# Sending 1/|p|^2 to tokens instead of p's inverse, and a reordered tail of the first MoE

### What is the reference?

```python
# attention, per batch (4) and head (8), over 768 tokens, head size 48
scale = minimum(mag, 0.999) / (mag + 1e-6);  a = (a_re, a_im) * scale     # complex decay
S = a_t * S + k_t v_t^T          # complex state, 48 x 48
y_t = q_t . Re(S)
# first MoE: x = y as 3072 tokens x 384
h = x @ w_in                     # 384 x 2048
g = where(h >= 1, h, where(h <= -1, 0, (h + 1)**2 / 4));  x2 = g @ w_out
# second MoE: 8 experts, d_ff 1024, gate by 8 Sinkhorn rounds
out += P[:, e:e+1] * (maximum(x2 @ w1[e], 0) @ w2[e])
```

### Which lines change?

The inverse is no longer formed. Only the reciprocal r of |p|^2 goes to tokens, by three transposes, and k is multiplied there first by r (`kr`), then by the two parts of p, whose transposes stay in PSUM. The banks of the steps behind are renamed to match. In the tail the split of x2 goes ahead of the tile's own split, the preparation of w1 goes one or two tiles later, and the first product of the second MoE goes ahead of the last `mm_out`. `ysum` gets two columns.

```diff
@@ GpSimd
-            def pre_inv(u):
-                pool.wait_ge(r_done, u + 1)
-                pool.wait_ge(i_there, 2 * u)
-                pool.tensor_tensor(pinv[:], p[:], rr[:].unsqueeze(1).to_broadcast([128, 2, KT, 128]), ALU.mult)\
-                    .then_inc(pinv_done, 1)
...
-                if 2 <= u + 1 < UNITS:
-                    pre_inv(u + 1)
@@ ScalarE
-                if u:
-                    act.wait_ge(floor_done, u)
-                act.activation(sq[:, 1], yr_u[:], ACT.Square, scale=2.0 ** -22, accum_out=ysum[:]).then_inc(ysq_done, 1)
+                if u > 1:
+                    act.wait_ge(floor_done, u - 1)
+                act.activation(sq[:, 1], yr_u[:], ACT.Square, scale=2.0 ** -22, accum_out=ysum[:, u % 2:u % 2 + 1]).then_inc(ysq_done, 1)
...
             for m in range(-1, TILES):
                 t = (GROUPS - 1) * TILES + m
+                if m == 2:
+                    x2_hi(GROUPS - 2)
                 g_hi(t - 1)
                 g_sq(t)
                 if m == 2:
-                    x2_hi(GROUPS - 2)
-                if m == 1:
-                    for part in range(3):
-                        w1_hi(0, 0, 0, part)
+                    w1_hi(0, 0, 0, 0)
+                    w1_hi(0, 0, 0, 1)
+                if m == 3:
+                    w1_hi(0, 0, 0, 2)
@@ VectorE
-            def by_k(u, parts=(0, 1)):
+            def k_by_r(u):
+
+                bound(u)
                 dve.wait_ge(k_in, 16 * (u + 1))
-                for n in parts:
-                    if n == 0:
-                        bound(u)
-                    dve.wait_ge(i_there, 2 * u + n + 1)
-                    dve.scalar_tensor_tensor(kt[:, :, n], att[2 + n][:, 0:DM].rearrange("p (h d) -> p h d", h=H), -R_ONE,
-                                             kb[:].rearrange("p (h d) -> p h d", h=H), ALU.mult, ALU.mult)\
+                if u == 0:
+                    dve.wait_ge(mask_done, 1)
+                dve.scalar_tensor_tensor(kr[:], att[2][:, 0:DM], -R_HALF, kb[:], ALU.mult, ALU.mult).then_inc(kr_done, 1)
+
+            def by_k(u):
+                dve.wait_ge(kr_done, u + 1)
+                for n in range(2):
+                    dve.scalar_tensor_tensor(kt[:, :, n], att[n][:, 0:DM].rearrange("p (h d) -> p h d", h=H), R_HALF,
+                                             kr[:].rearrange("p (h d) -> p h d", h=H), ALU.mult, ALU.mult)\
                        .then_inc(k_mul, 1)
...
             def first_unit():
                 by_q(0)
                 p_inv(0)
-                first_inv(0)
                 scale_sum(2)
-                by_k(0, (0,))
+                k_by_r(0)
+                by_k(0)
                 final(1)
-                by_k(0, (1,))
                 p_sum(1)
                 scale(2)
                 masked(0)
                 p_inv(1)
-                first_inv(1)
...
                 by_q(1)
-                blocks(1, 1, 3)
+                blocks(1, 1, 2)
+                k_by_r(1)
                 by_k(1)
-                blocks(1, 3, NI)
+                blocks(1, 2, NI)
...
+                k_by_r(u)
                 by_k(u)
...
             for m in range(-1, TILES):
                 t = (GROUPS - 1) * TILES + m
-                g_lo(t - 1)
                 if m == 2:
                     x2_lo(GROUPS - 2)
+                g_lo(t - 1)
...
-                if m == 1:
+                if m == 2:
                     w1_sums(0, 0, 0)
-                if m == 2:
+                if m == 3:
                     w1_lo(0, 0)
@@ TensorE
-            def inverse_by_tokens(u):
-                pe.wait_ge(pinv_done, u + 1)
-                to_tokens(u, pinv, i_there, 2)
+            def r_by_tokens(u):
+
+                if u:
+                    pe.wait_ge(xl_done, u)
+                pe.wait_ge(last_done, u + 1)
+                pe.wait_ge(floor_done, u + 1)
+                pe.matmul(att[2][:, DM:DM + KT + 1], ones[:], r_last[:, u % 4], start=True, stop=True)
+                for kk in range(KT):
+                    mm = pe.transpose(att[2][:, kk * 128:(kk + 1) * 128], rr[:, kk], ident[:])
+                mm.then_inc(r_there, 1)
...
             def q_and_k(u):
                 pe.wait_ge(q_mul, 2 * u + 2)
+                if u:
+
+                    pe.wait_ge(state_done, u)
+                by_channels(qt, qt_there, 3, 0)
+                pe.wait_ge(kr_done, u + 1)
+                pe.wait_ge(bound_done, u + 1)
+                by_channels(qt, qt_there, 2, 1)
+                pe.wait_ge(k_mul, 2 * u + 2)
+                by_channels(kt, kt_there, 0, 0)
                 if u % 2 and u >= 5:
                     pe.wait_ge(lg_done, u // 2 - 1)
-                by_channels(qt, qt_there, 0)
-                pe.wait_ge(k_mul, 2 * u + 2)
-                pe.wait_ge(bound_done, u + 1)
-                by_channels(kt, kt_there, 2)
+                by_channels(kt, kt_there, 1, 1)
...
-                if u < 2:
-                    state_sum(u)
-                    y_sum(u)
-                else:
-                    y_sum(u)
-                    state_sum(u)
+                y_sum(u)
+                state_sum(u)
...
             mm_out(GROUPS * TILES - 2)
-            mm_out(GROUPS * TILES - 1)
...
+            pe.wait_ge(x2_in[0], 32)
+            pe.wait_ge(w1_low, 1)
+            product("p1_0", 0, 0, ((W_11, X_11),))
+            mm_out(GROUPS * TILES - 1)
...
-                product("p1_0", j, ps, ((W_11, X_11),))
+                if not zero:
+                    product("p1_0", j, ps, ((W_11, X_11),))
```

More of the change, by code:

```diff
@@ L61 @@
 R_MAX = 2.0 ** 80
-R_ONE = 2.0 ** 60
+R_ONE, R_HALF = 2.0 ** 60, 2.0 ** 30
 P2_MIN = 2.0 ** -93
@@ L127, in build @@
         yr = sb("yr", [128, KT, 128], F32, ab)
-        ysum = sb("ysum", [128, 1], F32, ab)
+        ysum = sb("ysum", [128, 2], F32, ab)
         an = sb("an", [128, 2, NI, BKJ], F32, ab)
@@ L136, in build @@
         rr = sb("rr", [128, KT, 128], F32, ab)
-        pinv = sb("pinv", [128, 2, KT, 128], F32, ab)
+        kr = sb("kr", [128, DM], F32, ab)
         qb = sb("qb", [128, DM], F32, ab)
@@ L151, in build @@
         prod = tmp2[:].rearrange("p r k t -> p (r k t)")[:, 0:4 * BKJ].rearrange("p (q r n) -> p q r n", q=2, r=2)
-        mask_rows = pinv[:, 0, 0]
+        mask_rows = kr[:, 0:128]
         def araw(u):
@@ L236, in build @@
         p_done, sq_p, m_done, ln_p, r0_done = (sem(n) for n in ("p_done", "sq_p", "m_done", "ln_p", "r0_done"))
-        r_step, r_done, pinv_done = sem("r_step"), sem("r_done"), sem("pinv_done")
+        r_step, r_done = sem("r_step"), sem("r_done")
         last_done, bound_done = sem("last_done"), sem("bound_done")
@@ L243, in build @@
         y_checked = sem("y_checked")
-        p_there, i_there, qt_there, kt_there = (sem(n) for n in ("p_there", "i_there", "qt_there", "kt_there"))
+        p_there, r_there, qt_there, kt_there = (sem(n) for n in ("p_there", "r_there", "qt_there", "kt_there"))
         s_there, y_there, st_there, x_there = (sem(n) for n in ("s_there", "y_there", "st_there", "x_there"))
-        q_mul, k_mul, at_done, state_done, xl_done = (sem(n) for n in ("q_mul", "k_mul", "at_done", "state_done", "xl_done"))
+        q_mul, kr_done, k_mul = sem("q_mul"), sem("kr_done"), sem("k_mul")
+        at_done, state_done, xl_done = sem("at_done"), sem("state_done"), sem("xl_done")
         qs_done, ks_done, y_done, xh_done = (sem(n) for n in ("qs_done", "ks_done", "y_done", "xh_done"))
@@ L333, in load_k @@
                 if u:
-                    sp.wait_ge(k_mul, 2 * u)
+                    sp.wait_ge(kr_done, u)
                 sp.dma_start(kb[:], permuted(k[u // B, u % B])).then_inc(k_in, 16)
@@ L654, in p_root @@
                 if u:
-                    act.wait_ge(pinv_done, u)
+                    act.wait_ge(r_there, u)
                     act.wait_ge(last_done, u)
@@ L661, in stacks @@
             def stacks(u, half):
-                there, done, dst = ((qt_there, qs_done, qs), (kt_there, ks_done, ks))[half]
+                there, done, dst, from_ = ((qt_there, qs_done, qs, (3, 2)), (kt_there, ks_done, ks, (0, 1)))[half]
                 for n in range(2):
@@ L665, in stacks @@
                     act.activation(dst[0:96, 4 * n:4 * n + 4],
-                                   att[2 * half + n][0:96, :].rearrange("p (h t) -> p h t", h=4), ACT.Copy)\
+                                   att[from_[n]][0:96, :].rearrange("p (h t) -> p h t", h=4), ACT.Copy)\
                        .then_inc(done, 1)
@@ L670, in y_out @@
                 act.wait_ge(y_there, u + 1)
-                act.activation(y, att[2][:, 0:DM], ACT.Copy).then_inc(y_done, 1)
+                act.activation(y, att[0][:, 0:DM], ACT.Copy).then_inc(y_done, 1)
             def x_hi(u):
@@ L909, in scale @@
                    .then_inc(scaling, 1)
-                dve.tensor_scalar(r_last[:, u % 4, KT:KT + 1], ysum[:], 2.0 ** 64, None, ALU.mult).then_inc(floor_done, 1)
```

(39 more changed lines are left out.)

### What did one profiled run look like?

The page is one execution under the profiler, slowest core; times in us unless marked ns, Lnnn a source line. Parts: engine busy times, 40 slices in busy tenths (PEclk is TensorE's granted clock), DMA queues, the critical chain, the costliest instruction groups (busy, mean ns, idle before and its releaser), DMA issues.

```text
span 2312.3 us, 38147 instructions
## 1 busy us (share of the span) xinstructions
PE 2228.5 (96%) x13735; PEld 2080.2 (90%) x13735; DVE 1736.3 (75%) x3033; ACT 1000.8 (43%) x1689; POOL 506.5 (22%) x332
## 2 busy tenths in 40 slices
PE   3799999999998989999999999999999999999999
PEld 2799999999998889999998899999998999999998
DVE  7888888888855777677777777777778777776775
ACT  3565666556555424333344333443334333344332
POOL 0000000000000333222332223322323223332222
PEclk9899999999999999999999999999999999999999
DMA  4211111111103121111011230111111211011111
GB/s 122 83 49 50 53 50 49 50 50 49 43 29 123 42 82 56 55 55 55 31 51 55 83 107 30 55 55 55 55 42 41 82 56 55 29 53 54 54 55 28
DMA packets 70726, 131.34 MB, mean 57 GB/s; under 512 B 5512, under 2 KB 36488, under 8 KB 70536
## 3 DMA queue, kind: packets, MB, share of 16 engines
q1 hardware_dynamic: 70536, 129.14, 17.2%
HBM read 114.96 MB, written 14.16 MB: 56 GB/s over the span
## 4 chain that ended last, share of the span: by engine, by line
PE 88%; DVE 8%; issue 1%; ACT 1%; DMA 0%; POOL 0%; SPq 0%; DVEq 0%; ACTq 0%
PE bank L1536 15%; PE bank L1537 15%; PE bank L1538 15%; PE bank L1701 11%; PE bank L1702 11%; PE bank L1703 11%; PE bank L1485 2%; PE bank L1504 2%; PE bank L1514 2%; PE bank L1513 2%; PE bank L1471 1%; PE bank L1523 1%; DVE tmp L923 1%; DVE u_s L1319 1%; DVE x_raw L1215 0%
## 5 line engine op out<-in xcount | busy, mean ns | idle before, releaser
L1701 PE MATMUL bank<-w_h,h_h 128*128 128x384 f32 x1536 | 516.0, 336 | 11.2 <-DVE acc L1345 6.8
L1703 PE MATMUL bank<-w_h,h_l 128*128 128x384 f32 x1536 | 514.1, 335 | 0.0
L1702 PE MATMUL bank<-w_l,h_h 128*128 128x384 f32 x1536 | 514.0, 335 | 0.0
L597 POOL TENSOR_TENSOR h_l<-u_s,h_h 128x512 fp32r<-128x512 f32 x192 | 245.1, 1298 | 974.8 <-ACT h_h L830 974.8
L1537 PE MATMUL bank<-x_l,w_h 128*128 128x512 f32 x1056 | 414.4, 392 | 0.0
L1536 PE MATMUL bank<-x_h,w_h 128*128 128x512 f32 x1056 | 414.2, 392 | 0.0
L1538 PE MATMUL bank<-x_h,w_l 128*128 128x512 f32 x1056 | 413.3, 391 | 0.0
L1345 DVE SCALAR_TENSOR_TENSOR acc<-bank,prob,acc 128x384 f32<-128x384 f32 x352 | 214.5, 612 | 174.2 <-PE bank L1703 171.5
L1701 PEld LDWEIGHTS bank<-w_h,h_h 128*128 128x128 f32 x1536 | 288.9, 188 | 17.2 <-DVE acc L1345 10.0
L1702 PEld LDWEIGHTS bank<-w_l,h_h 128*128 128x128 f32 x1536 | 288.9, 188 | 2.0
L1703 PEld LDWEIGHTS bank<-w_h,h_l 128*128 128x128 f32 x1536 | 288.8, 188 | 0.0
(11 more groups left out here) (176 smaller groups left out, 4133.6 us busy)
## 6 DMA issues: line engine op xcount, KB each, us to landing
stage<-w_ SPq DMA_DIRECT2D x48, 768.0 KB, 6.6
w_raw<-w_ SPq DMA_DIRECT2D x96, 384.0 KB, 3.6
qb<-q_in_ SPq DMA_DIRECT2D x24, 192.0 KB
kb<-k_in_ SPq DMA_DIRECT2D x24, 192.0 KB
vb<-v_in_ SPq DMA_DIRECT2D x24, 192.0 KB
x_hi<-x2h_s SPq DMA_DIRECT2D x36, 128.0 KB, 1.8
x_lo<-x2l_s SPq DMA_DIRECT2D x36, 128.0 KB, 1.8
x_h<-x_hi SPq DMA_DIRECT2D x3, 1536.0 KB, 10.4
```

Source lines behind the costliest of these rows:

```text
L597: pool.tensor_tensor(tiles_of(h_l, name), group_sum(name), tiles_of(h_h, name).bitcast(F32), ALU.subtract).then_inc(hl_done, 1)
L1701: pe.matmul(dst, h_h[:, f, t_], w2h[:, fw], start=n == 0, stop=False)
L1702: pe.matmul(dst, h_h[:, f, t_], w2l[:, fw], start=False, stop=False)
L1703: mm = pe.matmul(dst, h_l[:, f, t_], w2h[:, fw], start=False, stop=n == 3)
```

### What were the times without the change?

| what | value |
|---|---|
| time, median of 3 runs | 2314.96 us (2314.71 to 2316.58) |
| profiled execution | 2314.06 us, span 2312.3 us |
| TensorE matmul busy | 2228.5 us, 96% |
| VectorE busy | 1736.3 us, 75% |
| ScalarE busy | 1000.8 us, 43% |
| GpSimd busy | 506.5 us, 22% |
| the inverse on GpSimd, 22 times | mean 1.843 us of one |
| 0 to 90 us | TensorE busy 37.62 us, granted clock 0.83 |
| 90 to 700 us | TensorE busy 605.68 us, granted clock 1.00 |
| 700 to 760 us | TensorE busy 53.12 us, granted clock 0.91 |

### Faster or slower?

New time over old: 0.995, so faster.

The changed kernel takes 2303.75 us (median of 5 runs, 2301.86 to 2304.32) against 2314.92 us before (5 runs); the ratio is 0.995, 95% interval [0.9936, 0.9963]. That is 11.2 us faster, where 18.0 was forecast, and outside the range of 2291 to 2303. The profiled execution took 2304.32 us, its span is 2302.5 us.

The account below looks back on a forecast made before the run. TensorE was taken to bound the kernel where the change acts. Transposes 6.7, start 4.7, tail 3.7 + 3.0 + 0.7 made 18.8 us, less about 1 us for waits appearing elsewhere: 2297 us, range 2291 to 2303.

Parts of the forecast that it names:

- Start: 4.7 us: Units 0 to 2: two inversions become multiplies, about 3 us; unit 2 no longer waits for GpSimd's product, 1.7 us less.
- 6.7 us over units 2 to 23: TensorE in the attention units: three transposes fewer, each worth its issue interval, save about 0.30 us a unit.
- The extra product of k on VectorE: One more multiply of about 0.54 us a unit should stay hidden, leaving over 1 us before TensorE reads k.
- The tail, 7.4 us: Wait for x2's split shrinks from 4.7 to about 1 us; slow clock behind it returns up to 3 us; filled wait 0.7.
- The other side: Longer k chain holds TensorE up 1.2 us in each of 22 units, clock falls: 26 us lost, near 2323; slower 0.02.

### Why was the prediction too high in its gain?

The forecast was 2297 us, the outcome 2303.75. The main cause is the start. The change also exchanges two matrix products in units 0 and 1, y's before the state's, and this costs 7.9 us. Put back alone in the changed kernel, the kernel took 2295.83 us instead of 2303.75; exchanged alone in the kernel before, it took 2322.45 instead of 2314.67. In the old order the state's product, which needs no masked scores, runs while VectorE still makes the masks, and VectorE does not wait for it in these units. In the new order TensorE stands idle for 4.7 us, y's product then runs at half clock (pairs of matmuls 0.43 us apart instead of 0.22, granted clock 0.50), the state's product comes behind it, and VectorE, which sets the pace of the first units, waits 7.9 us for the state. The loss needs both, the state queued behind y and the slow clock. With the old order put back, most of y still ran at half clock in unit 0, and VectorE's wait fell to 1.1 us. With the order kept and extra matmuls without use in the gap, the clock stayed up in unit 0 (0.98 from 45 to 56 us), the wait fell to 2.8 us and the kernel took 2297.47 us, 6.3 us less.

- "Start: 4.7 us": this is the step that failed. It counted VectorE's shorter chain in units 0 and 1 (about 3 us) and the missing GpSimd product in unit 2 (1.7 us), and put the exchanged products, which stood in the diff, at nothing; they cost 7.9 us. Unit 1 ended 6.1 us later than before instead of 3 us earlier. The 1.7 us came: TensorE's wait in unit 2 fell from 7.7 to 6.0 us. The 3 us came late if at all: with the exchange undone, unit 1 ended only 0.6 us earlier than before (76.35 against 76.99 us). But unit 7 ended 5.4 us ahead, of which the six units from 2 to 7 at 0.25 us are 1.5, so the start as a whole brought about 3.9 us, an estimate, instead of 4.7.
- "6.7 us over units 2 to 23", for three transposes less a unit at 0.30 us: right in kind, somewhat too large. Three transposes less take 0.33 us from TensorE's queue (0.61 to 0.28), but the traces gained 0.25 us a unit from unit 7 to 23 (4.0 us in 16 units), 5.5 us over 22. Three useless transposes a unit added to the changed kernel cost 3.9 us in all, 0.18 us a unit, though its trace was 5.65 us behind at the end of unit 23. In every second unit most of the freed time turns into small gaps.
- The extra product of k on VectorE stays hidden: right. k was there 1.1 us before TensorE asked for it.
- The tail, 7.4 us (3.7 of the wait for x2's split, 3.0 of the slow clock behind it, 0.7 of the last wait filled): right in mechanism, too small. Alone it was worth 9.3 us. The wait for x2 went completely and not only 3.7 of 4.7 us, because the split of x2 found ScalarE free the moment the sum was there; splitting x2 first gave 7.2 us. The product moved ahead of the last tile gave 2.0 us instead of 0.7: the wait behind it fell only from 2.1 to 1.6 us, but the clock no longer fell after it. Whether the shorter wait kept it up is open, since with the split of x2 moved alone it stayed up behind a wait of 2.3 us.
- "The other side", TensorE held up by k in each unit and a time near 2323, did not occur.
- With the exchange undone the kernel took 2295.83 us, 1.2 us from the forecast. That is partly luck: the start and the transposes brought less than forecast and the tail more.
- Summed: the attention part alone (tail left as it was) took 2309.68 us, 5.0 us faster; the tail alone 9.3 us; together 11.2. The missing 3.1 us isn't settled. Most of it may be scatter: by the spans of one profiled execution each, the attention part alone is 1.9 us ahead, the tail alone 9.0, both 9.8, so that 1.1 us is missing. The scatter is in the second MoE too, which the change doesn't touch: from the first maximum of the logits to the end, the profiled executions of all kernels take 1547.7 to 1551.0 us, and the changed kernel's takes 1550.4 against 1548.1 before.

The best version tried keeps everything of the change but the exchange, and took 2295.83 us; with matmuls without use in front of y's product, and the reciprocal of unit 2 earlier, 2293.59 us.

### What carries over to other kernels?

Where one engine waits, ask what fills the wait before moving the instruction that fills it: here a product of 1.5 us that needed no masks ran inside the wait, and moved behind the wait and the slow matmuls that followed, it cost 7.9 us. A wait of TensorE is priced as the wait plus the slow matmuls behind it, and above all as what a second engine loses when it needs the last of them: slow matmuls that nobody waits for cost little here. Read every hunk of a diff into the sum, also the one that only makes room for another, such as an order changed because a bank was taken.

### What did the runs show of the hardware?

The length of a wait alone did not set its price. Behind a wait of 2.1 us before the last tile, the kernel before ran at 0.60 from 752 to 756 us. At the same place the clock stayed at 1.00 behind a wait of 1.6 us, with the tail's product moved, but also behind one of 2.3 us, with only the split of x2 moved. Nor did equal waits cost the same: at the end of the first expert, behind the wait for the sum of the tiles that both kernels have (4.2 us before, 4.3 us after), the kernel before had a clock of 0.74 for 6 us and the changed one 0.55. The first is the kernel before, the second the changed kernel:

```profile
818.00:824.00 6.00, 6.00 (x27) 6.00 (x28) 0.84 (x2) 1.91 (x3) 5.48 (x3) 0.74 0.01 3
```

```profile
806.00:812.00 6.00, 6.00 (x21) 6.00 (x22) 0.78 (x2) 1.85 (x3) 5.54 (x3) 0.55 0.00 0
```

21 matmuls fit where 27 did, after the same wait. The two kernels have the same program in this stage and reach it 12 us apart. So the clock seems to follow something besides the kernel's own schedule, which may be one source of the 1 to 3 us between executions of the same kernel; no run here separates the two. The Trainium skill (TensorE: Matmul & The Clock Gate, "What's actually happening") calls what sets the gate free-running and the number of slow matmuls run-variable; these two rows fit that and don't prove it.

The granted clock of a profile can miss a slow stretch. With nothing but the two products exchanged in the kernel before, y's pairs in unit 0 start 0.43 us apart from 49.7 to 56.1 us, as at 0.50 in the changed kernel, while the row says 1.00:

```profile
45.00:56.00 11.00, 8.36 (x40) 8.06 (x39) 10.66 (x22) 4.86 (x9) 0.00 (x0) 1.00 0.03 9
```

The distance between matmuls is the safer sign.
